# The first two expert runs by 24 plain products each, and the sums of x made during them

**Profile.** The page is one execution under the profiler, slowest core; times in us unless marked ns, Lnnn a source line. Parts: engine busy times, 40 slices in busy tenths (PEclk is TensorE's granted clock), DMA queues, the critical chain, the costliest instruction groups (busy, mean ns, idle before and its releaser), DMA issues.

```text
span 791.8 us, 10359 instructions
## 1 busy us (share of the span) xinstructions
PE 766.4 (97%) x3841; PEld 630.5 (80%) x3841; DVE 499.3 (63%) x745; ACT 235.1 (30%) x362; POOL 475.7 (60%) x489
## 2 busy tenths in 40 slices
PE   9999767999999999999999999999999899999998
PEld 7878645888888888888888888888887788888887
DVE  7557886666666666666666666666669553636356
ACT  7322352232322322322322322322335231223110
POOL 8815775865955865866866856856767533342500
PEclk9999968999999999999999999999999999999999
DMA  9988020001021001021100120100100201000004
GB/s 340 300 270 264 2 106 0 29 26 54 27 67 54 28 26 46 36 67 37 43 28 30 51 67 27 54 28 27 53 28 1 79 8 47 27 27 27 1 0 160
DMA packets 26593, 51.32 MB, mean 65 GB/s; under 512 B 3112, under 2 KB 9008, under 8 KB 26544
## 3 DMA queue, kind: packets, MB, share of 16 engines
q1 hardware_dynamic: 26384, 50.64, 19.1%
q10 hardware_dynamic: 160, 0.02, 0.0%
HBM read 45.38 MB, written 5.28 MB: 64 GB/s over the span
## 4 chain that ended last, share of the span: by engine, by line
PE 80%; DVE 3%; issue 1%; POOL 1%; ACT 0%; ACTq 0%; DVEq 0%
PE banks L1638 40%; PE banks L1650 27%; PE banks L1611 8%; PE banks L1621 4%; DVE xs_l L1004 0%; DVE acc L1311 0%; DVE xc_l L1004 0%; POOL w_l L601 0%; DVE acc L1185 0%; DVE w_l L1004 0%; DVE hl_s L1353 0%; PE banks L1956 0%; DVE ring L1291 0%; DVE u L1272 0%; ACT hh L773 0%
## 5 line engine op out<-in xcount | busy, mean ns | idle before, releaser
L1311 DVE TENSOR_TENSOR acc<-banks,acc 128x512 f32<-128x512 f32 x215 | 146.5, 689 | 127.8 <-PE banks L1638 127.0
L601 POOL TENSOR_TENSOR hl<-ring,hh 128x512 fp32r<-128x512 f32 x96 | 124.4, 1304 | 138.0 <-ACT hh L773 138.0
L1638 PE MATMUL banks<-hh,d_h 128*128 128x512 f32 x384 | 149.4, 389 | 0.0
L1638 PE MATMUL banks<-hh,d_l 128*128 128x512 f32 x384 | 149.4, 389 | 0.0
L1638 PE MATMUL banks<-hl,d_h 128*128 128x512 f32 x384 | 149.4, 389 | 0.0
L773 ACT ACTIVATE hh<-ring 128x512 fp32r<-128x512 f32 x120 | 73.9, 629 | 251.1 <-DVE ring L1291 128.7
L1650 PE MATMUL banks<-xf_h,wf_h 128*128 128x512 f32 x320 | 128.1, 400 | 8.5 <-DVE v L1247 2.8
L1650 PE MATMUL banks<-xf_l,wf_h 128*128 128x512 f32 x320 | 127.3, 398 | 0.0
L1650 PE MATMUL banks<-xf_h,wf_l 128*128 128x512 f32 x320 | 127.0, 397 | 0.0
L1291 DVE SCALAR_TENSOR_TENSOR ring<-banks,pb 128x512 f32<-128x512 f32 x95 | 64.3, 690 | 51.6 <-PE banks L1650 50.2
L1638 PEld LDWEIGHTS banks<-hh,d_l 128*128 128x128 f32 x384 | 72.1, 188 | 15.0
(11 more groups left out here) (212 smaller groups left out, 1248.9 us busy)
## 6 DMA issues: line engine op xcount, KB each, us to landing
d_s<-in_moe_w SPq DMA_DIRECT2D x16, 512.0 KB, 3.3
up_raw<-in_moe_w SPq DMA_DIRECT2D x14, 512.0 KB, 3.4
w_raw<-in_w3T SPq DMA_DIRECT2D x16, 256.0 KB, 6.3
up_raw<-in_w SPq DMA_DIRECT2D x8, 512.0 KB, 3.3
pb<-route_scratch SPq DMA_DIRECT2D x12, 256.0 KB, 4.6
out<-acc SPq DMA_DIRECT2D x11, 256.0 KB, 2.1
wo_raw<-in_w_out SPq DMA_DIRECT2D x8, 256.0 KB, 5.2
chunk_w<-in_kT SPq DMA_DIRECT2D x8, 256.0 KB, 5.7
```

The lines of the kernel that those rows point to most:

```text
L601: return tt(dst, whole, high.bitcast(F32), ALU.subtract)
L1311: tt(cols, group_bank(g), cols, ALU.add).then_inc(acc_done, 1)
L1638: last = mm(group_bank(g), x, y, start=u == 0 and i == 0, stop=u == 1 and i == 2)
```

**Starting point.**

| what | value |
|---|---|
| time, median of 3 runs | 792.87 us (792.16 to 795.15) |
| the profiled execution's own time | 793.57 us |
| its span, first to last instruction | 791.8 us |
| mean granted TensorE clock | 0.985 |
| PE busy | 766.4 us (97%), 3841 records |
| DVE, POOL, ACT busy | 499.3, 475.7, 235.1 us |
| attention, first `outputs` to the first product of run 0 | 52.21 to 102.81 us |
| run 0's stretch, to run 1's second product | 102.81 to 135.04 us |
| first down group of run 1's hidden pieces (start of run 2) | 164.62 us |

**Computes.**

```python
# attention, per block of 64 tokens (q, k, v: [2, 8, 768, 64])
out[:, :, sl] = intra + inter          # masked scores times v, and q times the carried state
kv_state = lam_block * kv_state + einsum(kb * rev_pow, vb)
...
x = attn_out as [1536 tokens, 512]
p = domain_probs / domain_probs.sum(-1)
for e in range(4):                      # w1[e]: [512, 1024], w2[e]: [1024, 512]
    h = np.maximum(x @ w1[e], 0.0)
    out += p[:, e:e + 1] * (h @ w2[e])
...
return ((x @ w1) * (x @ w2) @ w3) @ w_out
```

**Modification.** Runs 0 and 1 (`DIRECT = 2`) no longer use the fast scheme. Each takes its six pieces by 24 plain products (72 matmuls) of x tiles and weight tiles; the 18 weight forms of these two runs are not made, only the high and low parts of the eight weight tiles, one instruction each of 128x1024. The high and low parts of the x tiles (`raw_high`, `raw_low`) are put where later the forms' parts go: ACT copies them when a third of the tokens is there (for the right third after each chunk), POOL subtracts, one 128x512 part a chunk from chunk 4 on (`raw_part`), and for each right chunk two more (`right_part`). Nothing of the forms is left in attention. The forms' sums are all on DVE, full width, between the gates of run 0; their high parts on ACT and low parts on DVE come during run 1 and the first half of run 2, each when the x tile that lies in its place has been read for the last time. PE does the six direct pieces of run 0 in a row, then in run 1 two down groups and one direct piece six times; from run 2 on the order is as before. The weight sums of run 2 on POOL, `d_low` and the hidden pieces keep their order there.

```diff
+    DIRECT = 2
...
+    RAW_HIGH = ((XB0, XB1, X15, X10), (XC0, XC1, X12, X9), (X1, X18, X19, X17))
+    RAW_LOW = ((XB0, XB1, X14, X2), (XC0, X4, X6, X7), (X1, X13, X20, X16))
...
-    FIRST_LINES = ("a1", "d1", "a2", "d2", "d", "a3", "a4", "b1", "a5", "e1", "c1", "a", "b", "c2", "e", "c")
+    DIRECT_PIECES = ("h0", "h1", "h2", "h3", "h4", "h5")
+    DIRECT_BANKS = ((2, 3, 4, 0, 1, 2), (3, 4, 2, 0, 1, 3))
+    DIRECT_FREED = ((0, 0, 0, 0, 0, 1), (2, 3, 6, 4, 5, 7))
...
     def order_of(Q):
+        if Q < DIRECT:
+            return ((0, 1, 4, 5, 2, 3), (4, 5, 0, 1, 2, 3))[Q]
...
# POOL
+            def raw_part(c, kt, high_done, low_done):
+                pool.wait_ge(high_done, kt // 2 + 1)
+                low(raw_low(c, kt), acc[:, kt, c * CW:(c + 1) * CW], raw_high(c, kt)).then_inc(low_done, 1)
+            def right_part(i):
+                cols = slice(i * P - 2 * CW, (i + 1) * P - 2 * CW)
+                pool.wait_ge(right_hi, i - NB + 1)
+                low(xf_l[:, X1, cols], acc[:, 0, tokens(i)], xf_h[:, X1, cols]).then_inc(right_lo, 1)
+                low(xf_h[:, X13:X16 + 1, cols], acc[:, 1:KT, tokens(i)], xf_h[:, X18:X17 + 1, cols]
+                    ).then_inc(right_lo, 1)
...
-                if i == 6:
-                    half = HALF[0]
-                    pool.wait_ge(att_left, i)
-                    tt(xf_s[:, X12:X13 + 1, half], acc[:, 0:2, part_of(1, half)], acc[:, 2:4, part_of(1, half)],
-                       ALU.subtract).then_inc(both_c[0], 1)
...
+                if ST <= i < NB:
+                    raw_part(0, i - ST, left_hi, left_lo)
+                if NB <= i:
+                    raw_part(1, i - NB, mid_hi, mid_lo)
+                if i > NB:
+                    right_part(i - 1)
+            right_part(NCH - 1)
...
# ACT, after attention
+            hidden_high(0)
+            hidden_high(1)
             d_high(0)
...
+            hidden_high(2)
+            hidden_high(3)
+            a_high(2)
...
# DVE, before attention
-            for j in range(2):
+            for j in range(DIRECT):
                 dve.wait_ge(wa_hi, a_to(j))
...
-                weight_sums(j)
-                weight_sums_low(j)
+                sub(wf_l[j][:, 0:2 * KT, :], up_tiles(j), wf_h[j][:, 0:2 * KT, :]).then_inc(wa_lo, 1)
...
# DVE, in attention's loop
-                if i == NB:
-                    dve.wait_ge(att_left, i)
-                    tt(xf_s[:, X12:X13 + 1, half], acc[:, 0:2, mid], acc[:, 2:4, mid], ALU.subtract).then_inc(both_c[1], 1)
...
# DVE, after attention
+            tt(xf_s[:, X6:X2 + 1:X2 - X6, :], acc[:, 1:KT:2, right], acc[:, 1:KT:2, mid], ALU.add).then_inc(form_sum, 1)
...
+            gate_direct(0, 0)
...
+            tt(form(X19), form(X2), form(X7), ALU.subtract).then_inc(form_sum, 1)
+            tt(xf_s[:, X12:X13 + 1:X13 - X12, :], acc[:, 0:2, mid], acc[:, 2:KT, mid], ALU.subtract).then_inc(form_sum, 1)
+            gate_direct(0, 1)
...
+            add_groups(0, (4, 5))
+            form_low(1, slice(X18, X17 + 1))
+            gate_direct(1, 2)
...
# PE
+            def direct(w, k):
+                c, f = divmod(order_of(w)[k], 2)
...
+                    pe.wait_ge((left_lo, mid_lo, right_lo)[c], (KT, KT, 2 * ST)[c])
...
+                if DIRECT_FREED[w][k]:
+                    pe.wait_ge(r_ready, DIRECT_FREED[w][k])
+                for kt in range(KT):
...
+                        last = mm(ps[DIRECT_BANKS[w][k]], x, y, start=kt == 0 and i == 0, stop=kt == KT - 1 and i == 2,
+                                  skip_group_check=True)
...
+            for k in range(OUTS):
+                direct(0, k)
+            for k in range(OUTS):
+                groups(0, (2 * k, 2 * k + 1))
+                direct(1, k)
+            for w in range(DIRECT, NQ):
```

More of the change, by code:

```diff
@@ L361, in tokens, with raw_high, raw_low, form_summed @@
             return slice(i * P, (i + 1) * P)
[L363 to L371, removed]
         def a_to(w):
-            return to(w, 2, 1)
+            return total(w, 1, 2, 1)
         def sums_to(w):
-            return to(w, 9, 4)
+            return total(w, 0, 9, 4)
         def s_to(w):
-            return to(w, 2, 1)
+            return total(w, 0, 2, 1)
+        def raw_high(c, kt):
+            return xf_h[:, RAW_HIGH[c][kt], :]
+        def raw_low(c, kt):
+            return (xf_l if RAW_LOW[c][kt] == RAW_HIGH[c][kt] else xf_h)[:, RAW_LOW[c][kt], :]
+        def form_summed(name):
+            return SUMS.index(name) + 1
         def second(w):
@@ L1108, in keep_state @@
                 last.then_inc(state_ready, 1)
-            half = HALF[1]
-            right, mid, left = part_of(2, half), part_of(1, half), part_of(0, half)
             dve.wait_ge(tables_in, 48)
@@ L1165, in right_low, with negative_sum @@
-            def right_low(n, which):
-                dve.wait_ge(right_hi, n)
-                sub(xf_l[:, which, :], xf_s[:, which, :], xf_h[:, which, :]).then_inc(right_lo, 1)
-            right_low(2, X19)
-            right_low(3, X20)
-            right_low(4, X17)
+            left, mid, right = (slice(c * CW, (c + 1) * CW) for c in range(NC))
+            def negative_sum(dst, a, b):
+                return nc.vector.scalar_tensor_tensor(out=dst, in0=a, scalar=-1.0, in1=b, op0=ALU.mult, op1=ALU.subtract)
@@ L1174, in _, with form, form_made, form_low @@
+            def form(x):
+                return xf_s[:, x, :]
+            def form_made(name):
+                dve.wait_ge(form_sum, form_summed(name))
+            def form_low(n, forms):
+                dve.wait_ge(form_hi, n)
+                sub(xf_l[:, forms, :], xf_s[:, forms, :], xf_h[:, forms, :]).then_inc(form_lo, 1)
             x11, x21 = acc[:, 0:KH, 0:CW], acc[:, KH:KT, 0:CW]
@@ new lines, in _ @@
+            add_groups(0, (10,))
+            form_low(4, slice(X2, X2 + 1))
+            add_groups(0, (11,))
+            gate_direct(1, 5)
+            for w in range(DIRECT, NQ):
+                add_groups(w - 1, (0,))
+                if w == DIRECT:
+                    form_low(5, slice(XC1, X12 + 1))
+                add_groups(w - 1, (1, 2))
+                a3_keep(w)
+                add_groups(w - 1, (3,))
+                begin_e(w)
+                add_groups(w - 1, (4,))
+                begin_d(w)
+                begin_c(w)
+                z_keep(w)
+                if w == DIRECT:
+                    form_low(6, slice(X9, X4 + 1))
+                add_groups(w - 1, (5,))
```

526 lines of the change are left out of this document (168 added, 358 removed).

**After the run.** New time over old: 0.9743, so faster.

The changed kernel takes 773.01 us (median of 4 runs, 772.65 to 773.28) where the kernel before takes 793.06 (792.16 to 795.15, with one more run than the 792.87 had): a ratio of 0.9743, interval 0.9723 to 0.9763. The forecast was 774.5, the range 768.5 to 783.0. The profiled execution took 772.77 us, with a span of 771.0; before it was 793.57 and 791.8, so the spans differ by 20.8 us.

What follows compares the result with a forecast made beforehand. PE bounds steady expert runs; waits and lower clock cost time in attention and run 0. Head -1.0, attention -10.8, runs 0 and 1 -6.6 sum to -18.4: 775.2 us profiled, 774.5 as median; range 768.5 to 783.0.

Steps and rivals of the forecast that it cites:

- Head, -1.0: Before attention: the mask comes earlier, so 1.0 us of PE's 1.14 us wait for it goes; bounds 0 and 1.3.
- Attention, -10.8: In attention: 8.4 us of waits and 2.4 us of lower clock go; bounds 0 and 11.
- the two causes that the prediction named: In attention: x sums hold PE up by their own time on DVE and by POOL's long instructions in front of DVE.
- Runs 0 and 1, -6.6: First two expert runs: 55.2 us instead of 61.8, from matmuls, first group's wait, lower clock and small waits.
- The 48.9 us of matmuls: Expert runs 0 and 1: 216 direct and down-product matmuls at 0.2265 us each take 48.9 us.
- S: Expert run 0's end: the first down group waits 3.5 us for POOL's four hidden low parts; ends 0 and 4.7.
- C: Behind the first down group's wait: nine matmuls at a lower clock cost 1.8 us; ends 0 and 10.4.
- R: Expert runs 0 and 1: small waits, where a keep queues behind a DVE low part, cost 1.0 us; ends 0 and 3.
- (1): The first down group does not wait, POOL and DVE staying out of each other's way: 768.7 us; chance 0.15.
- (2): Expert run 1 is held up repeatedly, gate 9 waiting for hidden low 6: 8.6 us more, 783.1 us; chance 0.12.
- (3): Attention keeps its waits, POOL's low parts standing in front of DVE's q: 785.3 us; chance 0.05.
- (4): PE stays at the lower clock through both direct expert runs, making the kernel slower: 815.9 us; chance 0.03.

Runs made afterwards that it cites:

- s_d_early: The changed kernel with the copy of the first down weights put first in ACT's list; 772.88 us.
- att_dve: The changed kernel with DVE's seven old x sums put back between attention's chunks as extra work whose output nobody uses; 779.50 us.
- att_pool: The changed kernel with POOL's four old sums and two 1536-element instructions put back in attention as extra unused work; 779.12 us.
- head_old: The changed kernel with eight weight sums and two low parts for each of the first two expert runs put back on DVE ahead of attention, unused; 779.94 us.
- sums_spread2: The changed kernel with one x sum before attention's last copy, gates before most sums, two sums after the first groups' copies, down weights' copy earlier; 768.91 us.
- s_sums_late: The changed kernel with two x sums moved from ahead of DVE's fourth gate to behind it; 771.63 us.
- s_both: The changed kernel with the first down weights' copy first in ACT's list and two x sums moved behind DVE's fourth gate; 773.27 us.
- att_both: The changed kernel with both DVE's seven x sums and POOL's old sums and long instructions put back in attention as extra unused work; 787.21 us.
- wait_plus1: The changed kernel with one more POOL instruction of 1024 elements a partition ahead of expert run 0's first hidden low part; 776.59 us.

**Why the prediction was right, and where it was off.**

**Head, -1.0: -1.09.** The mask came 2.7 us earlier and PE's wait of 1.14 went, as said. The rest of the 2.7 has no use, since PE's own matmuls ahead of it last until then. The figure is surer from the wait than from the two start times: with the same head, and without a wait, the first outputs start anywhere from 49.98 (`s_d_early`) to 51.12 us.

**Attention, -10.8: -10.48** (50.60 to 40.12). Waits of 8.4 us and the lower clock behind them went; 0.5 us of small state waits is left in the whole of it. Each of the two causes that the prediction named, put back alone, makes attention longer: `att_dve` by 7.07 and `att_pool` by 2.84 us, and both of them by 14.70, more than there was to lose, as POOL has its new low parts besides. That POOL's long instructions hold PE up by way of DVE shows only where DVE's sums are there too; alone they do it by the decayed keys.

**Runs 0 and 1, -6.6: -9.27.** No run puts the fast scheme back here, so that the chain of keeps was what they lost rests on the rows: the waits for `v` and `xf_l` are gone, and the clock of the stretch with run 0 is 1.00 for 0.74. The 48.9 us of matmuls are right. S was 3.5 and is 3.17, and its steps hold one by one, counted from the first direct matmul: the second gate out at 8.0 (98.60 + 0.68 - 91.24 = 8.04), the two copies done at 9.7 (9.66), the fourth hidden low at 18.8 to 19.9 (110.89 - 91.24 = 19.65), PE there at 16.3 (107.70 - 91.24 = 16.46). POOL's part of that, without DVE beside it, would have been 2.40 + 4 x 1.29 = 7.6 and took 9.92: 2.4 us of delay, between the 1.5 of the row's 0.37 each and the 2.6 of four whole sums. The page "SBUF — State Buffer" of the Trainium skill, section "Who interferes with whom", by whose rule S was 3.6, is the nearer of the two at 3.17; in `s_d_early` the trace agrees with it outright, a sum of 0.68 us taking 2.29 while POOL's low part runs.

**The step that failed is C**, "nine times 0.2 = 1.8 us" for the lower clock behind that wait. In the profiled execution it is 0: the matmuls behind 111.03 come at the full rate. R was 1.0; of it 52.54 - 48.9 - 3.17 = 0.5 is left, and no wait is in that, as PE's busy time equals the 32.75 us behind the first group's wait. C (1.8), R (0.5) and S (0.3) are the 2.6 us by which runs 0 and 1 did better. C was taken from one wait of the kernel before as if every such wait brought it, and the runs show that it comes in some executions and not in others. The same wait stands in the profile of `head_old`:

```profile
117.00 0.47 PE L1564 MATMUL banks<-hh,d_h 128*128 128x512 f32 x1 [3.17 <-POOL hl L613]
...
118.55 0.63 PE L1564 MATMUL banks<-hh,d_h 128*128 128x512 f32 x1
...
121.54 0.50 PE L1597 MATMUL banks<-xf_l,wf_h 128*128 128x512 f32 x1
...
151.36 0.39 PE L1564 MATMUL banks<-hh,d_h 128*128 128x512 f32 x1
```

Here eight matmuls come 0.427 apart from 118.55 on, 8 x 0.2 = 1.6 us, and from the first direct matmul (97.21) to run 2's first group (151.36) it is 54.15 us for the 52.54 of the changed kernel, 1.6 more. In the profile of `s_d_early` it is eight again, from 110.82 on, behind 3.30 us. So where the lower level comes, C's size is nearly right. Of the changed kernel's four executions two have a granted clock of 1.000, with spans of 770.8 and 771.0, and two have 0.998, with 771.5; where these two lost it no trace shows, and they are only 0.5 to 0.7 us longer. Where the wait is gone, nine executions of nine have 1.000. So C belongs in the sum as a chance, not as a full price. What decides it at 3.2 us wasn't settled.

**Rivals.** (1), no wait of the first group, was priced at 768.7 us. The change doesn't do it, but `sums_spread2` does, and takes 768.91.

(2), the ring behind hidden low 6, is there, on POOL and DVE:

```profile
132.89 6.57 POOL L612 TENSOR_TENSOR hl<-ring,hh 128x512 fp32r<-128x512 f32 x4
...
135.80 0.69 DVE L1179 SCALAR_TENSOR_TENSOR ring<-banks,pb 128x512 f32<-128x512 f32 x1 [1.25 <-POOL hl L612]
```

The estimate against it was wrong. It had POOL past that low 34 us and some after the first direct matmul, ahead of PE's 43; DVE's gate 9 goes at 135.80 - 91.24 = 44.6, after a wait of 1.25 us for POOL. POOL's list had stood idle twice for 1.9 us ahead of hidden lows 4 and 5, and the weight parts of run 2, put at 10.7 us, took 12.9, from 117.67 to 130.57. PE has no wait up to 143.78 all the same, but not by the margin that the prediction gave; that this rival cost nothing was luck as far as its argument goes.

(3) and (4) did not come: no state wait is over 0.2 us, and the clock is 1.00 through both direct runs of the profiled execution. Of the signs listed, the mask before 51.3 (48.68), the first direct matmul near 91 (91.24), the one wait of 2.5 to 4.7 us (3.17) and 29.9 us a run came as said; run 2's first group stands at 143.78 instead of 146, and the ten matmuls at 0.43 are the ones that didn't.

**What to carry to other kernels.**

Work that a faster algorithm needs up front (sums, partial sums, their low parts) can cost more than it saves where the engines that make it are also the ones the main engine waits for: here 24 more matmuls in two runs cost some 4.8 us of PE time, and with the 20.8 us by which the span fell some 25 us of waits and lower clock went. Between DVE and POOL an instruction is priced by what runs beside it: moving one of them against the other's list mostly moved the loss here, and it went when sums were put into idle time or behind the awaited low parts. Look for idle stretches just ahead of the crowded one (DVE's 1.9 us before attention's last copy), and for rings that tie one engine's list to another's.

**What was not expected.**

Between 2.5 and 3.3 us the length of a wait doesn't say whether the lower clock follows. In the profiles of these runs the lower level came behind 2.56 us (`s_sums_late`, granted clock 0.81 from 112 to 117 us), 2.86 (`s_both`, 0.66 from 110 to 115), 2.90 (`att_dve`, 16 state products in 1.97 us), 3.17 (`head_old`) and 3.30 (`s_d_early`), and not behind 2.88 (`att_pool`) nor behind 3.17 in the changed kernel. Behind 3.98 (`att_pool`), 4.58 (`head_old`), 5.46 (`att_both`) and 5.49 (`wait_plus1`) it came.

A DVE instruction with one input is held up too: the negation of 512 elements, 0.41 us where POOL is idle, took 3.64 beside POOL's 1536-element instruction in `att_both`. The Trainium skill's page "SBUF — State Buffer", section "Who interferes with whom", lists that operation among those that may take the ports shared with GpSimd, and the trace agrees.
